# Opening of a fused attention and two-MLP kernel: fewer zero products, the first w3 piece first in the load queue, four w3 products moved ahead

### What is the reference?

```python
# attention, batch 4, heads 8, seq 768, head_dim 48
for t in range(S):
    state = alpha[:, :, t, :, None] * state + np.einsum('bhd,bhe->bhde', k[:, :, t], v[:, :, t])
    y[:, :, t] = np.einsum('bhd,bhde->bhe', q[:, :, t], state)
# first MLP on x = y as 3072 tokens x 384, d_ff 2048
h = x @ w_in
g = np.maximum(h, 0.0) + alpha * np.minimum(h, 0.0)
x = g @ w_out
# second MLP, d_ff 1024
a = x @ w1
b = x @ w2
out = (a * b @ w3) @ w_out
```

### Which lines change?

`WARM_UP` goes from 50 products of width 8 and 16 of width 64 to 48 and 8. `load_piece(0)` is issued ahead of the first k, the first q and the first decays. The function `w3_product` is moved out of `pe_program` and otherwise unchanged. Two w3 products run before the first scores, and two between the scores of levels 0 and 1. `W3_AT` gives back four: 2 in place of 4 behind visit 1, and 4 in place of 6 behind visit 3. So behind visit 3, 16 products are done in both kernels.

```diff
-W3_AT = [0, 4, 6, 6, 4, 4, 5, 5, 4, 4, 4, 4, 4]
-WARM_UP = [(50, 8), (16, 64)]
+W3_AT = [0, 2, 6, 4, 4, 4, 5, 5, 4, 4, 4, 4, 4]
+WARM_UP = [(48, 8), (8, 64)]
+W3_EARLY = (2, 2)
@@ in sp_program
+            load_piece(0)
             sp.dma_start(kb_sb[0:ROWS, 0, :], kb[0, :, 0:WIDTH]).then_inc(s_k0, 16)
             load_q(0)
             sp.dma_start(kb_sb[0:ROWS, 1, :], kb[0, :, WIDTH:2 * WIDTH]).then_inc(s_kb, 16)
-            load_piece(0)
             load_piece(1)
@@ in attention_pe
             if k == 1 and u < UNITS:
                 score_product(pe, u, 0)
+                if u == 0:
+                    for n in range(W3_EARLY[0], W3_EARLY[0] + W3_EARLY[1]):
+                        w3_product(pe, n)
                 score_product(pe, u, 1)
@@ in pe_program
             warm_up()
-            done = 0
+            for n in range(W3_EARLY[0]):
+                w3_product(pe, n)
+            done = sum(W3_EARLY)
             for s in range(EARLY):
                 attention_pe(pe, s // VISITS, s % VISITS)
                 for n in range(done, done + W3_AT[s]):
-                    w3_product(n)
+                    w3_product(pe, n)
                 done += W3_AT[s]
@@ in act_program
-            made, copied = 0, 0
+            made, copied = sum(W3_EARLY), 0
```

More of the change, by code:

```diff
@@ L682, in q_state, with w3_product @@
                 mm.then_inc(s_qs, 1)
+        def w3_product(pe, n):
+            m, kk = (n % 2, n // 2) if n < W3_PAIR else divmod(n, F2)
+            if m < 2:
+                if kk in [piece[0] for piece in W3_PIECES] and m == 0:
+                    n = [piece[0] for piece in W3_PIECES].index(kk)
+                    pe.wait_ge(s_first_w[n], 48)
+            elif kk == 0:
+                pe.wait_ge(s_w3[m % RING], 16 * ((m - 2) // RING + 1))
+                pe.wait_ge(s_wpc, m - 1)
+            mm = pe.matmul(wp_bank[m % 2][:, 0:DM], w3_sb[m % RING][:, kk, :], w_out2_sb[:, kk, :],
+                           start=(kk == 0), stop=(kk == F2 - 1))
+            if kk == F2 - 1:
+                mm.then_inc(s_wp, 1)
         def attention_pe(pe, u, k):
@@ L718, in warm_up @@
                         pe.matmul(wp_bank[0][0:X3, 0:width], zeros[:, 0:X3], zeros[:, 0:width], start=True, stop=True)
[L720 to L732, removed]
             def h_block(i, f):
```

### Where does the old version spend its time?

One profiled execution on the slowest core, in us unless ns is written; L12 is line 12 of the kernel. 1 busy time (PEld: TensorE's weight loads), 2 busy tenths in 40 slices (PEclk: granted clock), 3 DMA queues, 4 the chain that ended last, 5 costly groups with the idle time before them and its releaser, 6 DMA issues.

```text
span 867.3 us, 22081 instructions
## 1 busy us (share of the span) xinstructions
PE 855.3 (99%) x9460; PEld 693.6 (80%) x9460; DVE 398.4 (46%) x584; ACT 288.0 (33%) x515; POOL 278.6 (32%) x272
## 2 busy tenths in 40 slices
PE   8999999999999999999999999999999999999998
PEld 6566888888888888888888888888888888888886
DVE  3454888555555556565555456423222222323221
ACT  3444454343434243434333234222222222222212
POOL 5442756555554545464644224300000000000000
PEclk9999999999999999999999999999999999999999
DMA  8883444242214221413210043020201001020000
GB/s 258 280 280 125 163 140 129 85 143 75 85 33 156 61 84 59 143 43 96 70 56 3 5 128 121 8 73 2 73 1 36 37 14 60 0 73 1 37 1 36
DMA packets 28096, 70.97 MB, mean 82 GB/s; under 512 B 4144, under 2 KB 9456, under 8 KB 26768
## 3 DMA queue, kind: packets, MB, share of 16 engines
q1 hardware_dynamic: 28000, 69.56, 25.3%
HBM read 57.36 MB, written 11.01 MB: 79 GB/s over the span
## 4 chain that ended last, share of the span: by engine, by line
PE 94%; DMA 3%; SPq 1%; ACT 1%; issue 1%; DVE 0%; ACTq 0%
PE bank L297 15%; PE bank L298 15%; PE bank L299 15%; PE more_score_banks L297 8%; PE more_score_banks L298 8%; PE more_score_banks L299 8%; PE score_banks L613 4%; PE score_banks L297 4%; PE score_banks L298 4%; PE score_banks L299 4%; PE bank L632 4%; PE bank L729 3%; PE bank L677 1%; PE score_banks L657 1%; PE score_banks L644 1%; DMA v_sets_sb<-v_sets 1%
## 5 line engine op out<-in xcount | busy, mean ns | idle before, releaser
L1092 POOL TENSOR_TENSOR g_lo<-g,g_hi 128x512 fp32r<-128x512 f32 x96 | 128.3, 1336 | 200.0 <-ACT g_hi L1221 199.7
L1221 ACT CAST g_hi<-g 128x512 fp32r<-128x512 f32 x96 | 59.7, 622 | 299.0 <-DVE g L979 299.0
L977 DVE TENSOR_SCALAR g<-bank,alpha_sb 128x512 f32<-128x512 f32 x96 | 72.0, 750 | 178.1 <-PE bank L299 178.0
L1021 DVE TENSOR_TENSOR ab<-a_sb,bank 128x512 f32<-128x512 f32 x48 | 33.0, 688 | 186.3 <-PE bank L299 126.3
L297 PE MATMUL bank<-x_hi,w_in_hi 128*128 128x512 f32 x288 | 112.8, 392 | 0.3 <-ACT wp_stage L1211 0.3
L298 PE MATMUL bank<-x_lo,w_in_hi 128*128 128x512 f32 x288 | 112.2, 390 | 0.0
L299 PE MATMUL bank<-x_hi,w_in_lo 128*128 128x512 f32 x288 | 112.0, 389 | 0.0
L1040 POOL TENSOR_TENSOR k_decayed<-k_decayed,products 112x512 f32<-112x512 f32 x60 | 74.8, 1247 | 73.1 <-PE score_banks L613 57.7
L297 PE MATMUL more_score_banks<-g_hi,w_out_hi 128*128 128x512 f32 x192 | 80.2, 418 | 0.0
L298 PE MATMUL more_score_banks<-g_lo,w_out_hi 128*128 128x512 f32 x192 | 75.3, 392 | 0.0
L299 PE MATMUL more_score_banks<-g_hi,w_out_lo 128*128 128x512 f32 x192 | 74.9, 390 | 0.0
(11 more groups left out here) (108 smaller groups left out, 1581.2 us busy)
## 6 DMA issues: line engine op xcount, KB each, us to landing
k_and_decay<-k_and_decay_columns SPq DMA_DIRECT2D x11, 896.0 KB, 6.2
v_sets_sb<-v_sets SPq DMA_DIRECT2D x12, 768.0 KB, 5.1
q<-q_columns SPq DMA_DIRECT2D x12, 448.0 KB, 5.7
v_sets_sb<-v_sets SPq DMA_DIRECT2D x12, 384.0 KB, 4.2
v_rows_sb<-v_rows SPq DMA_DIRECT2D x12, 384.0 KB, 3.6
first_mlp_out<-x_out SPq DMA_DIRECT2D x18, 256.0 KB, 2.4
x_lo<-first_mlp_out SPq DMA_DIRECT2D x6, 768.0 KB, 4.7
out<-out_sb SPq DMA_DIRECT2D x18, 256.0 KB, 2.2
```

Source lines behind the costliest of these rows:

```text
L977: dve.tensor_scalar(t, h_bank[:, :], 0.0, alpha_sb[:, f:f + 1], ALU.min, ALU.mult).then_inc(s_neg, 1)
L1021: dve.tensor_tensor(ab[f % 2][:, :], a_sb[f % 2][:, :], b_bank[f % 2], ALU.mult).then_inc(s_ab, 1)
L1092: pool.tensor_tensor(g_lo[n % RING][:, :], g[n % 2][:, :], g_hi[n % RING][:, :].bitcast(F32), ALU.subtract).then_inc(s_glo, 1)
L1221: act.copy(g_hi[n % RING][:, :], g[n % 2][:, :]).then_inc(s_ghi, 1)
```

### What were the times without the change?

| what | value |
|---|---|
| time, median of 3 runs (lowest to highest) | 869.9 us (869.86 to 871.65) |
| the profiled execution: its own time, its span | 869.27 us, 867.3 us |
| TensorE (PE) busy | 855.3 us, 99% of the span |
| VectorE, ScalarE, GpSimd busy | 398.4, 288.0, 278.6 us |
| DMA data moved | 70.97 MB, mean 82 GB/s |
| chain of work that ended last | PE 94%, DMA 3%, SyncE's queue 1% |
| first 8 us: PE busy, DMA rate | 6.69 us, 194 GB/s |
| 8 to 12 us | 1.58 us, 381 GB/s |
| 40 to 60 us | 18.29 us, 256 GB/s |
| 100 to 150 us | 50.00 us, 135 GB/s |

### What did the forecast say?

The prediction took loads waiting for each other to bound the kernel until 31.2 us, then TensorE. 0 from TensorE, 0.3 to 0.8 us more from loads and small stall shifts gave 870.2 us, 868.4 to 871.6 8 times in 10.

### Faster or slower?

Slower: a run takes 0.72% more time than it did.

| | kernel before | changed kernel |
|---|---|---|
| median of 7 runs (lowest to highest) | 869.86 us (867.59 to 874.06) | 875.64 us (874.09 to 880.39) |
| the profiled execution: its own time, its span | 869.27 us, 867.3 us | 877.35 us, 875.3 us |

The ratio is 1.0072, with a 95% interval of 1.0046 to 1.0098: the change made the kernel slower by about 6 us. The profiled execution of the changed kernel was 1.7 us above its median, so its trace shows a little more loss than a typical run has.

The account below looks back on a forecast made before the run.

Parts of the forecast that it names:

- 0 from TensorE, ... and small shifts of TensorE's stalls behind it: Across the kernel: TensorE's earlier products add 0 to the time, and its later stalls shift slightly, with no size given.
- The loads: Opening load queue: first decays land 0.5 to 1.2 us later, partly made up; cost 0.3 to 0.8 us.
- The chain: From 1.65 to 31.2 us, loads waiting for each other carry the chain; TensorE carries it only after w3's third block lands.
- TensorE's gain: Opening: filled wait and less slow clock, up to about 3 us, lost in a longer wait at 31.2 us.

### Why was the prediction wrong?

Forecast were 870.2 us, within 868.4 to 871.6, most likely no change; measured were 875.64 us, 0.72% slower (0.46 to 0.98).

**The main cause.** Ten zero products fewer at the start cost 4 to 5 us, because every TensorE instruction behind them stands elsewhere in the 16 kB blocks in which its code is fetched, and TensorE then waits longer for code (pauses of 6.6 us in place of 3.2 in the first 60 us). The rest, 2.5 us, is the load order. With 56 zero products in place of 66, and nothing else changed, the kernel took 874.18 us beside 869.27 (ratio 1.0044, 1.0027 to 1.0062). With 56 that took as long as the 66 had, it was as slow (1.0057); with 66 that were shorter by 1.3 us it was unchanged (1.0000, 0.9990 to 1.0009). With ten zero products given back to the changed kernel it took 871.62 us in place of 875.64.

**The step that failed: "0 from TensorE, ... and small shifts of TensorE's stalls behind it".** The trace before had three pauses without a releaser, 3.2 us in the first 60 us. The prediction allowed for small shifts of TensorE's stalls, but read no row for them and put no time on them; that term measured 4 to 5 us. The pauses are where a block of code had not come in time: 125 to 127 matmul records apart, or twice that. In the changed kernel's profile they were 6.6 us, and the longest two (2.69 and 2.29 us) stand at 42 to 53 us, in code that was not changed. Behind the one of 2.29 us the granted clock was at the lower level, 0.50, and ten matmul records took 5.19 in place of 3.49 us; behind the one of 2.69 us it stayed at 1.00.

**The loads: the direction held, the size did not.** The prediction said that w3 piece 0 at the head of the queue would let the first decays land 0.5 to 1.2 us later. They landed 3.0 us later (11.64 in place of 8.66 us): 1.4 us because they were issued at 3.06 in place of 1.65 us, and 1.6 us because they were then under way for 8.58 in place of 7.00 us. That the queue would make up for the start was the wrong thought. With the load order alone the kernel took 871.74 us (ratio 1.0028, 1.0016 to 1.0039), 2.5 us slower where 0.3 to 0.8 were set down. This term was too small as well, and alone it already brings the time just past the 871.6 us at the top of the range.

**The chain: wrong after the change.** The prediction let the loads carry the chain until the third block of w3 landed at 31.2 us. In the changed kernel it landed at 32.5 us, and TensorE, which came to its products at 33.36 us, did not wait for it. The late decays took the chain over through GpSimd's products: the scores of level 3 came at 19.41 in place of 16.68 us, and this 2.7 to 2.8 us stayed in the timeline until 40 us.

**TensorE's gain: right that it would not show.** The prediction set TensorE's own gain at nothing. Filling its wait of 2.42 us for the decayed k was indeed worth nothing. One wait of 2.66 us, for piece 1, stood in its place, and the mean granted clock of the first 20 us was 0.91 before and after. Nor did the moved products cost anything: with 66 zero products the changed kernel was as slow as the load order alone makes it (1.0027 and 1.0028).

**The sum.** The two parts measured by themselves, 0.28% and 0.44%, make 0.72%, the measured loss. That agreement is closer than their intervals allow one to ask for, and the profile shows that they do act on each other: with the load order alone the decays' delay made TensorE 4.75 us late at 21 us and took its pauses away, and the mean granted clock of its first 20 us was 0.77, where the changed kernel kept 0.91. That the two parts add up is in part luck.

**What is shown, and what is open.** That the number of instructions makes the loss is shown by the runs with equal time and with equal number. That the pauses are waits for code is read from the traces: the ten profiles have 25 such pauses in their first 60 us, all at block ends, and each ended 2.3 to 2.8 us after a code packet began. Why a packet comes late is only in part known. Full DMA engines go with it: in the changed kernel packets came 5.2 and 5.4 us after the block end before them, in stretches where the engines' share was 0.96 and 0.95. When the burst of loads for the third unit was held back to 44.83 us in the kernel with 56 short zero products, the pause of 3.93 us behind record 850 fell to 0.64, and one of 3.07 us came at the next block. But the packet for record 850 still came 3.4 us after the block end behind record 725, with the engines idle (0.00) from 41.0 to 43.5 us, where with 66 zero products it took 1.4 us; the reason for that is open. The kernel stayed slow by its median (875.3 us beside 868.86 for the same hold with 66), so no run here shows the time coming back with the contention gone.

The loss is also not the same in every execution. With 56 zero products that took as long as the 66 had, one run was 868.77 us and five were 873.92 to 876.19 us. That a packet was in time in the one and late in the five would fit, but only the one was profiled.

### What carries over to other kernels?

Instructions that cost no time still have a place. In a long unrolled stream whose loads keep the DMA engines full, as here, a changed number of instructions early on can cost or give microseconds far behind it, so test a shorter warm-up once with its number of instructions kept and once with its time kept, before the effect is put down to the work. A pause that splits a group of like matmuls, without a releaser, is a sign of it: count the records between pauses, and look for the code queue's packet 2 to 3 us before the end of each. And a load put at the head of a queue can delay the load that the slowest chain hangs on by more than its issue time: here by 3.0 us, of which 1.4 us were the issue.

### What did the runs show of the hardware?

- Code comes in packets of 16.4 kB (75, 1.23 MB), one for about 126 matmuls with their weight loads, through the same DMA engines as the data. In the kernel before, a packet came 1.4 us after the block end before it was passed (40.51 to 41.9 us); in the changed kernel the same one came 5.4 us after (44.95 to 50.3 us), with the engines nearly full (share 0.95). With idle engines one still took 3.4 us, so the load on the engines is not all that counts.
- TensorE's pauses for code, 25 in ten profiles, ended 2.3 to 2.8 us after the packet began.
- After pauses of 2.29, 3.07 and 3.93 us w3 products ran at half the clock for some microseconds; after pauses of 1.20, 1.32 and 2.69 us they did not. So a pause can be paid for twice, as with 56 short zero products, where 3.93 us of standing still were followed by 2.39 us lost to slow products, and its length alone does not say whether it is.
- The time of one kernel with the same code and loads can differ between executions by 5 us and more: 868.77 us, and 873.92 to 876.19 us.
